# Grouping the up and down products of a second MLP by two, and loading its first input half a batch sooner

## The edit

The products and the down groups follow one another as up 0, up 1, down 0, down 1, up 2, up 3, down 2, down 3, up 4, up 5, down 4, up 6, down 5. In the very first pair the two groups that the first MLP left over stand behind products 1 and 4, and the copies of its last output come later. The load of the first input of the second MLP moves from the last half batch of the first MLP to the half before. The load of a pair's down weights waits for one product more.

```diff
@@ -1023,11 +1023,12 @@
             if has_pair(h, last):
                 for n in range(seven.PIECES):
                     seven.store(sp, b, n)
-            if last and h == 1:
+            if last and h == 0:
 
                 seven.all_stored(sp, B)
                 sp.wait_ge(s.y_stored, 48)
                 xin.load(sp, 0)
+            if last and h == 1:
 
                 sp.wait_ge(gate_done, F * i + 9)
                 first_weights(sp)
@@ -1330,6 +1332,9 @@
                     sp.wait_ge(prod, 7 * n)
                 if not (last and pair == M - 1):
                     W.load_up(sp, (pair + 1) % M)
+                if not (first and pair == 0):
+
+                    sp.wait_ge(prod, 7 * n + 1)
                 W.load_down(sp, pair)
                 if first and pair == 0:
                     left.store(sp)
@@ -1399,9 +1404,7 @@
                 copies = pair == 0 and not first
                 act.wait_ge(prod, 7 * n + 1)
                 nc.scalar.activation(u[:, 0, :], bank(pair, 0), ACT.Copy).then_inc(u1_done, 1)
-                if first and pair == 0:
-                    left.copy_act(act)
-                else:
+                if not (first and pair == 0):
                     hi(n - 1, pair - 1, C12)
                 if copies:
 
@@ -1414,6 +1417,8 @@
                 for q in split[0:1]:
                     xin.hi(act, i + 1, 1 - turn, q)
                 sigmoid(n, C21, 4)
+                if first and pair == 0:
+                    left.copy_act(act)
                 if copies:
                     copy(i - 1, 2)
                 hi(n, pair, C21)
@@ -1465,8 +1470,6 @@
                 dve.wait_ge(u1_done, n + 1)
                 split_before(n, C11, none)
                 mix(n, pair, 1, c[:, C11, :], u1, ALU.add, 0)
-                if none:
-                    left.copy_dve(dve)
                 mix(n, pair, 2, u2, u1, ALU.add, 0)
                 gate(n, C11)
                 mix(n, pair, 3, u3, u2, ALU.add, 2)
@@ -1479,6 +1482,8 @@
                         xin.difference(dve, i + 1, step)
                 split_before(n, C21, none)
                 mix(n, pair, 4, c[:, C21, :], u3, ALU.subtract, 3)
+                if none:
+                    left.copy_dve(dve)
                 mix(n, pair, 5, u4, u2, ALU.add, 0)
                 split_before(n, C22, none)
                 mix(n, pair, 5, c[:, C22, :], u3, ALU.add, 0)
@@ -1503,6 +1508,9 @@
 
         BEFORE = {0: 6, 1: 7}
         THIS = {3: 1, 4: 2, 5: 3, 6: 4}
+
+        TILES_AT = {1: (0, 1), 3: (2, 3), 5: (4,), 6: (5,)}
+        LEFT_AT = {1: 0, 4: 1}
 
         def product(i, turn, n, pair, j, first):
             if j == 0:
@@ -1551,13 +1559,14 @@
                 for j in range(7):
                     product(i, turn, n, pair, j, first)
                     if first and pair == 0:
-                        if j < 2:
-                            left.down(pe, j)
-                    elif j < TT:
+                        if j in LEFT_AT:
+                            left.down(pe, LEFT_AT[j])
+                        continue
+                    for t in TILES_AT.get(j, ()):
                         if pair == 0:
-                            down(i - 1, n - 1, M - 1, j, False)
+                            down(i - 1, n - 1, M - 1, t, False)
                         else:
-                            down(i, n - 1, pair - 1, j, first)
+                            down(i, n - 1, pair - 1, t, first)
```

## The computation

```python
def reference(q, k, v, p, ...):
    attn_out = _attn_ref(q, k, v, p)                  # (8, 8, 576, 64)
    x = attn_out.transpose(0, 2, 1, 3).reshape(4608, 512)
    x = _moe_ref(x, ...)      # rms norm, (silu(x @ w_gate) * (x @ w_val)) @ w_out, d_ff 1536
    return _moe2_ref(x, ...)

def _moe2_ref(x, w_in, w_out):                        # w_in (512, 2048), w_out (2048, 512)
    h = x @ w_in
    g = h * (1.0 / (1.0 + np.exp(-1.702 * h)))
    return (g @ w_out).astype(np.float32)
```

## Baseline

| What | Value |
|---|---|
| time, median of 3 runs (lowest to highest) | 1582.96 us (1582.38 to 1584.03) |
| time of the profiled execution | 1583.38 us |
| span of the profiled execution | 1581.6 us |
| TensorE (PE) busy | 1541.1 us, 97% |
| VectorE (DVE) busy | 769.7 us, 49% |
| ScalarE (ACT) busy | 640.8 us, 41% |
| GpSimd (POOL) busy | 600.0 us, 38% |
| second MLP, TensorE busy | 398.2 us in up products (L1518), 447.0 us in down products (L1540) |
| mean granted clock of TensorE | 0.992 of full speed |

### Its profile

One profiled execution on the slowest core, in us unless ns is written; L12 is line 12 of the kernel. 1 busy time (PEld: TensorE's weight loads), 2 busy tenths in 40 slices (PEclk: granted clock), 3 DMA queues, 4 the chain that ended last, 5 costly groups with the idle time before them and its releaser, 6 DMA issues.

```text
span 1581.6 us, 29153 instructions
## 1 busy us (share of the span) xinstructions
PE 1541.1 (97%) x10808; PEld 1356.2 (86%) x10808; DVE 769.7 (49%) x1418; ACT 640.8 (41%) x1362; POOL 600.0 (38%) x629
## 2 busy tenths in 40 slices
PE   6879999999999999999999999999999999999998
PEld 4548889898989898898898888888888888888887
DVE  4874544445454545455445445444534544544333
ACT  4765544444454544444433333323333333323222
POOL 1336434434343434344454333433432433432222
PEclk9989999999999999999999999999999999999999
DMA  9972212112121112112336456537456546554642
GB/s 382 403 299 70 93 53 83 66 62 84 49 82 52 70 43 89 59 69 108 115 135 246 161 213 233 219 148 298 153 214 232 215 156 260 192 204 168 239 176 110
DMA packets 63083, 249.24 MB, mean 158 GB/s; under 512 B 5393, under 2 KB 22801, under 8 KB 46865
## 3 DMA queue, kind: packets, MB, share of 16 engines
q1 hardware_dynamic: 62992, 248.01, 41.5%
HBM read 200.28 MB, written 47.71 MB: 157 GB/s over the span
## 4 chain that ended last, share of the span: by engine, by line
PE 91%; DVE 4%; ACT 2%; DMA 1%; issue 1%; POOL 1%; SPq 0%; DVEq 0%; ACTq 0%
PE ps L1540 25%; PE ps L1518 22%; PE ps L1162 19%; PE ps L1175 18%; PE ps L220 3%; PE ps L129 1%; DVE max L686 1%; PE ps L845 1%; PE ps L834 0%; DMA x_raw<-yT 0%; PE ps L801 0%; DVE sum L724 0%; DVE a L716 0%; PE ps L154 0%; DVE max L713 0%
## 5 line engine op out<-in xcount | busy, mean ns | idle before, releaser
L1540 PE MATMUL ps<-w_down,h_part 128*128 128x512 f32 x1728 | 447.0, 394 | 1.5 <-POOL h_part L1360 1.5
L1518 PE MATMUL ps<-x,w_up 128*128 128x384 f32 x2016 | 398.2, 336 | 0.4 <-issue 0.2
L1360 POOL TENSOR_TENSOR h_part<-c,h_part 128x384 fp32r<-128x384 f32 x192 | 197.8, 1041 | 487.9 <-ACT h_part L1389 487.9
L1518 PEld LDWEIGHTS ps<-x,w_up 128*128 128x128 f32 x2016 | 359.2, 188 | 26.1 <-issue 1.0
L1540 PEld LDWEIGHTS ps<-w_down,h_part 128*128 128x128 f32 x1728 | 317.4, 188 | 56.1 <-POOL h_part L1360 2.1
L1162 PEld LDWEIGHTS ps<-h_part,w_rest 128*128 128x128 f32 x2304 | 314.4, 188 | 54.8 <-issue 50.0
L1162 PE MATMUL ps<-h_part,w_rest 128*128 128x288 f32 x2304 | 347.5, 300 | 1.5 <-DVE y_out L1118 1.4
L1175 PE MATMUL ps<-a_part,m_part 128*128 128x288 f32 x2304 | 338.4, 296 | 10.4 <-DVE hid L1126 7.5
L1175 PEld LDWEIGHTS ps<-a_part,m_part 128*128 128x128 f32 x2304 | 315.8, 189 | 14.8 <-DVE hid L1126 9.1
L1045 POOL TENSOR_TENSOR h_part<-hid,h_part 128x288 fp32r<-128x288 f32 x192 | 159.2, 829 | 362.2 <-ACT h_part L1083 362.2
L1126 DVE TENSOR_TENSOR hid<-hid,ps 128x288 f32<-128x288 f32 x192 | 86.3, 449 | 282.9 <-ACT hid L1081 282.8
(11 more groups left out here) (93 smaller groups left out, 963.3 us busy)
## 6 DMA issues: line engine op xcount, KB each, us to landing
w_up<-w2d SPq DMA_DIRECT2D x48, 1792.0 KB, 7.3
w_down<-w2d SPq DMA_DIRECT2D x48, 1024.0 KB, 9.4
w2d<-ring SPq DMA_DIRECT2D x56, 256.0 KB, 2.0
k<-kT SPq DMA_DIRECT2D x8, 1152.0 KB, 10.7
q<-qT SPq DMA_DIRECT2D x8, 1152.0 KB, 11.0
yT<-y_out SPq DMA_DIRECT2D x16, 576.0 KB, 3.0
x_raw<-yT SPq DMA_DIRECT2D x6, 1536.0 KB, 12.2
v<-v SPq DMA_DIRECT2D x8, 1024.0 KB, 11.5
```

What stands on the lines that cost most here:

```text
L1360: nc.gpsimd.tensor_tensor(part[:, 1, :], c[:, k, :], part[:, 0, :].bitcast(F32), ALU.subtract).then_inc(h_lo, 1)
L1518: last = nc.tensor.matmul(bank(pair, j), W.tile(pair, j, w, k), xin.x[turn][:, j, x, k, :], start=(k == 0 and q == 0), stop=(k == 1 and q ...
L1540: last = nc.tensor.matmul(ps[:, t, :], h_part[:, pair % 2, k, h, at:at + P], W.down[:, pair % 2, f, w * BANK:w * BANK + BANK], start=(pair ...
```

## Measured

Faster: a run takes 0.62% less time than it did.

| | before | after |
|---|---|---|
| median (lowest to highest) of 4 runs each | 1583.35 us (1582.38 to 1584.03) | 1573.12 us (1572.93 to 1573.35) |
| ratio, with 95% interval | | 0.9938 (0.9925 to 0.995) |
| span of the profiled execution | 1581.6 us | 1571.1 us |
| mean granted clock of TensorE | 0.992 | 0.992 |

What follows compares the result with a forecast made beforehand. TensorE, 97% busy, was taken as the bound, so only its idle stretches, lowered clock or switches could give time: 6.5 + 1 + 0.8 + 0.5 = 8.8 us, so 1574.2 us, 8 times in 10 between 1571.5 and 1577.5.

Steps and rivals of the forecast that it cites:

- The stall is worth 6.5 us: Last half batch of the first MLP: TensorE's idle 3.88 us plus 1.51 and 1.12 us at a lowered clock all go.
- The early load starts near 776.2 and lands near 783.7, just in time: Second MLP's first input load follows the last ring stores and lands near 783.7; its first reader comes at 783.9.
- Four switches fewer per pair between up and down products bring some 1 us: Pairs of the second MLP: saving four of twelve up/down switches per pair may bring 1 us over the kernel.
- A down group behind the last up product covers the 0.8 us before the last down groups: End of the kernel: one down group after the last up product covers TensorE's 0.8 us wait before the tail.
- The new order at the seam is worth 0.5 us: Seam between the two MLPs: the reordering there was taken to bring 0.5 us.
- the seventh up product has less time until its bank is free: PSUM bank reused after 2.4 instead of 3.8 us; missing by 0.25 us in 47 pairs loses 11.8 us; slower: 0.03.

## Looking back

### Why the prediction was right

The main cause of the gain, 6.3 of 10.2 us, is that a stall in the last half batch of the first MLP is gone. In it VectorE and ScalarE, which work in order, came to the first readers of a transfer that had only just been issued, and everything behind those readers, which TensorE needed to go on, waited with them. The early load alone brought 6.3 us (1577.24 against 1583.53 us), and leaving the load late but moving its readers back by two steps brought 6.0 us (1577.53 us). That second run shows that it was the queue and not the lateness of the data. Another 4.2 us come with the new order of the up and down products: with the load put back late and all else as in the kernel after, the time was 1579.32 us.

The Trainium skill, on the page "PSUM — Partial Sum Buffer" in the section "Engine vs sequencer instructions", says that "ScalarE/VectorE/GpSimdE queues are strict FIFO". The trace of before agrees: VectorE stood idle for 6.30 us before its first reader, ScalarE for 5.82 us, and TensorE, which needed VectorE's next result, for 3.88 us, until 791.43.

Point by point:

- *The stall is worth 6.5 us: 3.88 us of idle time, and 1.51 and 1.12 us in two groups of matmuls at a lowered clock.* Right. From the same point of the program to the first up product the kernel after takes 6.6 us less. The granted clock after the idle stretch was 0.51, which is the lower of TensorE's two levels, 1.2 GHz; with the stall gone it was 1.00. So 2.6 us of the 6.6 were the price of the clock, paid after the wait was over.
- *The early load starts near 776.2 and lands near 783.7, just in time.* Right in what mattered. It was issued at 777.02, and its first reader ran at 783.95 without a wait.
- *Four switches fewer per pair between up and down products bring some 1 us.* Wrong in the mechanism, and too small. The pairs gained 2.3 us, 15.70 to 15.65 us each. With one pair of down groups taken apart, so that there were ten switches instead of eight, the period stayed at 15.64 us and the time was 1572.89 us against 1573.12. The gain is at the head of each pair, 4.92 to 4.84 us for its first two up and two down groups, and not in the number of switches. There the first down group had waited for the low part of the hidden values, which GpSimd makes: its first weight load started 0.05 us after GpSimd had finished, in nearly every pair. In the new order the group stands one product later and GpSimd is done 0.32 us before. The prediction had no term for this wait inside the pairs.
- *A down group behind the last up product covers the 0.8 us before the last down groups.* Right in the mechanism: a wait of 0.78 us, for GpSimd's low part, is gone from the trace. It was worth a little more, 1.2 us from the start of the last pair to the end.
- *The new order at the seam is worth 0.5 us.* Too small, and taken without a mechanism: it was 1.0 us, nearly all of it the wait of the first down group for its low part (0.73 us in the trace's row, 0.97 us from start to start).
- *A rival: the seventh up product has less time until its bank is free, and could wait in every pair.* It did not come about. In the whole second MLP TensorE idles 0.3 us before up products and not at all before down products.

The forecast of 1574.2 us was 1.1 us above the measured 1573.12 us. The stages of the two profiles differ by 6.6 us in the last half batch, 2.3 in the pairs, 1.2 in the tail and 1.0 at the seam, 11.1 us in all, where the prediction added up 8.8. The term for the pairs was short by 1.3 us, that for the seam by 0.5 and that for the tail by 0.4. That the total came nearer than its terms is luck: the profile after came to the changed stages 0.6 us later, and the forecast was counted from 1582.96 us, 0.4 us below the median of the four runs.

### What to carry to other kernels

Look in the trace for an engine whose idle time ends with a DMA while TensorE idles behind it: an instruction that prefetches for a later stage should stand in its queue only where its data have already come, and either an earlier load or a later reader does that (6.3 and 6.0 us here). Count the matmuls after the stall too, since they ran at half the clock for a while. Where groups of matmuls alternate without idle time, fewer switches between them gain nothing by themselves. The worth of a new order lies in when each group needs its operands: here a down group that stands one product later no longer meets GpSimd's low part late, at the seam, in the pairs and before the tail. A delay of 0.05 us in a pair stands in no list of waits; it shows when the same groups are compared from start to start.

### What the runs showed of the hardware that was not expected

Switching between the up products (128x384 into one PSUM bank) and the down products (128x512 into another) costs nothing that can be read. In the kernel after two down groups in a row take 2.76 us; in the kernel before a single one between up groups takes 1.39 us, half of it. Two up groups in a row take 2.08 to 2.11 us, a single one 1.04. A weight load that started 0.09 us late (0.26 us behind the load before it, where 0.17 is usual) cost the pair 0.05 us.

The stall of 3.88 us cost TensorE another 2.6 us after it had ended: the next 5.7 us ran at a granted clock of 0.51, 24 matmuls in place of 46. The Trainium skill, on the page "TensorE: Matmul & The Clock Gate" in the section "What's actually happening", says that an idle TensorE falls to 1.2 GHz; the trace agrees, with 0.51 of 2.4 GHz.
